# Token layer's first product in fp32 instead of three fp32r products, with x copied by a DMA

**Profiler page.** The page is one execution under the profiler, slowest core; times in us unless marked ns, Lnnn a source line. Parts: engine busy times, 40 slices in busy tenths (PEclk is TensorE's granted clock), DMA queues, the critical chain, the costliest instruction groups (busy, mean ns, idle before and its releaser), DMA issues.

```text
span 848.9 us, 15131 instructions
## 1 busy us (share of the span) xinstructions
PE 824.3 (97%) x5656; PEld 669.5 (79%) x5656; DVE 422.5 (50%) x829; ACT 412.5 (49%) x914; POOL 265.7 (31%) x202
## 2 busy tenths in 40 slices
PE   8999999999999998899999999999999999999998
PEld 4666776767777766788888888888899989898996
DVE  6897878787877774501211211211214819156380
ACT  4887887877878785211211201211114737355461
POOL 0062415142332323470200100120291726428170
PEclk9999999999999999999999999999999999999999
DMA  9311111111111114000000000000320010100101
GB/s 266 111 48 47 48 48 46 46 46 46 46 46 46 50 16 149 1 1 0 1 1 1 0 1 1 1 0 1 128 71 2 1 51 1 45 17 0 49 0 62
DMA packets 20906, 32.70 MB, mean 39 GB/s; under 512 B 4416, under 2 KB 11136, under 8 KB 20864
## 3 DMA queue, kind: packets, MB, share of 16 engines
q1 hardware_dynamic: 20864, 32.13, 11.7%
HBM read 27.41 MB, written 4.72 MB: 38 GB/s over the span
## 4 chain that ended last, share of the span: by engine, by line
PE 84%; DVE 6%; ACT 6%; issue 3%; POOL 0%; ACTq 0%; DVEq 0%; POOLq 0%
PE score L1203 17%; PE score L1318 12%; PE score L999 5%; PE out_t L1218 4%; PE turn_y L1218 4%; PE mixed L1218 4%; PE turn_x L1218 4%; DVE prob L858 4%; PE out_t L1303 4%; PE out_t L1094 4%; PE mixed L1146 3%; PE mixed L1094 3%; PE turn_y L1303 3%; PE mixed L1303 3%; PE turn_x L1303 3%
## 5 line engine op out<-in xcount | busy, mean ns | idle before, releaser
L921 DVE SCALAR_TENSOR_TENSOR h<-score,h 128x512 fp32r<-128x512 f32 (+1 forms) x60 | 38.3, 638 | 243.5 <-ACT h L693 243.5
L693 ACT ACTIVATE h<-score 128x512 fp32r<-128x512 f32 (+1 forms) x60 | 33.3, 555 | 250.5 <-PE score L1203 250.5
L841 DVE TENSOR_SCALAR_CACHE_REDUCE negs<-score,neg_scale 128x576 f32<-128x576 f32 x144 | 112.7, 816 | 58.7 <-PE score L999 34.0
L858 DVE SCALAR_TENSOR_TENSOR prob<-negs,thresh,exps 128x576 f32<-128x576 f32 x144 | 134.2, 964 | 0.3 <-ACT thresh L594 0.3
L591 ACT ACTIVATE exps<-negs,neg_max 128x576 f32<-128x576 f32 x144 | 104.6, 772 | 1.9 <-DVE negs L841 1.5
L999 PE MATMUL score<-qk 64*128 64x288 f32 x512 | 85.5, 434 | 1.6 <-DVE negs L841 1.0
L1203 PE MATMUL score<-uh,w1h 128*128 128x512 f32 (+1 forms) x240 | 86.9, 368 | 0.0
L1203 PE MATMUL score<-uh,w1l 128*128 128x512 f32 (+1 forms) x240 | 86.8, 368 | 0.0
L1203 PE MATMUL score<-ul,w1h 128*128 128x512 f32 (+1 forms) x240 | 86.8, 368 | 0.0
L559 POOL TENSOR_TENSOR zl<-z,zh 128x512 fp32r<-128x512 f32 x32 | 54.2, 1694 | 98.7 <-ACT zh_t L779 98.7
L999 PEld LDWEIGHTS score<-qk 64*128 64x128 f32 x512 | 46.9, 188 | 28.0 <-issue 13.1
(11 more groups left out here) (184 smaller groups left out, 2010.0 us busy)
## 6 DMA issues: line engine op xcount, KB each, us to landing
qk<-in_qk SPq DMA_DIRECT2D x16, 640.0 KB, 3.9
vm<-in_v SPq DMA_DIRECT2D x16, 320.0 KB, 4.2
result<-ostage SPq DMA_DIRECT2D x16, 256.0 KB, 2.1
w1f<-in_moe_w_ch SPq DMA_DIRECT2D x4, 768.0 KB, 10.8
w2f<-in_moe_w_ch SPq DMA_DIRECT2D x4, 768.0 KB, 7.4
wif<-in_moe_w_in SPq DMA_DIRECT2D x1, 2048.0 KB, 7.8
wof<-in_moe_w_out SPq DMA_DIRECT2D x8, 256.0 KB, 2.6
wt2f<-in_moe_w_tok SPq DMA_DIRECT2D x1, 576.0 KB, 9.4
```

The lines of the kernel that those rows point to most:

```text
L841: nc.vector.tensor_scalar(negs[:, i, h, :].rearrange("p (c s) -> p c s", c=2), raw_of[h], neg_scale[:, 0:1], None, ALU.mult, ALU.min, accu ...
L858: nc.vector.scalar_tensor_tensor(out=prob[:, i, h * S:(h + 1) * S], in0=negs[:, i, h, :], scalar=thresh[:, i, h:h + 1], in1=exps[i][:, h, ...
L921: nc.vector.scalar_tensor_tensor(out=h3[:, n % RING, 1, 0:w], in0=hidden_banks[n % 4][:, 0:w], scalar=0.0, in1=h3[:, n % RING, 0, 0:w].bit ...
```

**Old kernel.**

- median of 3 runs: 849.59 us (848.68 to 851.25)
- profiled execution, its own time: 850.66 us
- its span: 848.9 us
- granted TensorE clock, mean: 0.997
- busy in the span: PE, DVE, ACT, POOL: 97%, 50%, 49%, 31%
- chain that ended last: PE, DVE, ACT: 84%, 6%, 6%

**Computes.**

```python
# attention, per head
scores = scale * np.matmul(q, k.transpose(0, 1, 3, 2))
thresh = np.max(scores, axis=-1, keepdims=True) - tau
scores = np.where(scores >= thresh, scores, -1000000000.0)
attn = softmax(scores)                      # sum + 1e-9
x = np.matmul(attn, v)                      # -> (4, 576, 512)
# token and channel layer
xt = x.transpose(0, 2, 1)
h = np.maximum(xt @ w_tok1, 0.0) @ w_tok2   # w_tok1 576x256, w_tok2 256x576
u = x + h.transpose(0, 2, 1)
h2 = np.maximum(u @ w_ch1, 0.0) @ w_ch2
y = u + h2
# last layer: w_in 512x1024, three taps over tokens, gate, w_out 1024x512
h = np.maximum(y @ w_in, 0.0)
out = (h * sigmoid(conv3(h))) @ w_out
```

**Change tried.**

`mix_hidden` multiplies x and `w_tok1` as plain fp32: 5 matmuls in place of 15 per product. x of each pair is copied by a DMA on SyncE's queue from `x32` into `xs`, a buffer of two pairs. GpSimd no longer runs `split_x` nor `split_wt` for `w_tok1`; its split of `w_tok2` stays, and no longer comes behind them. The waits for `x_split` become waits for `x_copied`.

```diff
-    xh = x_parts.put("xh", [P, NT, 2 * P], F32R)
-    xl = x_parts.put("xl", [P, NT, 2 * P], F32R)
+    xs = x_pairs.put("xs", [P, NT, 2 * P])
...
-    wt1h = s1.put("wt1h", [P, NT, DT], F32R)
-    wt1l = s1.put("wt1l", [P, NT, DT], F32R)
+    wt1 = s1.put("wt1", [P, NT, DT])
...
+            def copy_x(at):
+                pair = at.g - 1
+                mine = slice((at.k - 1) % 2 * P, (at.k - 1) % 2 * P + P)
+                sp.wait_ge(x_done, pair + 1)
+                sp.wait_ge(short_x, pair + 1)
+                if at.hid:
+                    sp.wait_ge(tok_done, at.g - 1)
+                sp.dma_start(xs[:, :, mine], x32[:, :, :]).then_inc(x_copied, DMA)
...
                     load_v(g + 1, 1 - par)
+                if at.pv:
+                    copy_x(at)
...
-            def split_x(at):
-                pair = at.g - 1
-                mine = slice((at.k - 1) % 2 * P, (at.k - 1) % 2 * P + P)
-                pool.wait_ge(x_done, pair + 1)
-                pool.wait_ge(short_x, pair + 1)
-                if at.hid:
-                    pool.wait_ge(tok_done, at.g - 1)
-                pool.nop(nofuse=True)
-                copy(xh[:, :, mine], x32[:, :, :]).then_inc(xs_hi, 1)
-                pool.wait_ge(xs_hi, pair + 1)
-                pool.nop(nofuse=True)
-                nc.gpsimd.tensor_tensor(xl[:, :, mine], x32[:, :, :], xh[:, :, mine].bitcast(F32), ALU.subtract) \
-                    .then_inc(x_split, 1)
...
-            pool.wait_ge(set_once, 2)
-            def split_wt(kts):
-
-                pool.wait_ge(s_done, 2 * NT)
-                pool.wait_ge(wt_loaded, 3 * DMA)
-                for kt in kts:
-                    split_weight(wt1h[:, kt, :], wt1l[:, kt, :], wt1f[:, kt, :], wt_split)
-
             def body(at):
                 g, k = at.g, at.k
                 if at.mix:
                     add_u(g - 4)
                 for i in range(KT if at.hid else 0):
                     rest_of_token(at, i)
-                if at.pv:
-                    split_x(at)
                 if at.mix:
                     add_u(g - 3)
-                if k == 1:
-                    split_wt(range(NT))
                 if k == 2:
+                    pool.wait_ge(wt_loaded, 3 * DMA)
                     for kt in range(KT):
                         split_weight(wt2h[:, kt, :], wt2l[:, kt, :], wt2f[:, kt, :], wt_split)
...
-                n = 0
                 for kt in range(NT):
-                    for wt, x in ((wt1h, xh), (wt1l, xh), (wt1h, xl)):
-                        mm = nc.tensor.matmul(mixed[:, 0:2 * P], wt[:, kt, i * P:(i + 1) * P], x[:, kt, :],
-                                              start=(n == 0), stop=(n == 3 * NT - 1))
-                        n += 1
+                    mm = nc.tensor.matmul(mixed[:, 0:2 * P], wt1[:, kt, i * P:(i + 1) * P], xs[:, kt, :],
+                                          start=(kt == 0), stop=(kt == NT - 1))
                 mm.then_inc(tok_done, 1)
```

More of the change, by code:

```diff
@@ L92, in build @@
     W1_EARLY = 7
-    x_parts = Region(w1l_at - 2 * size([P, NT, 2 * P]))
-    xh = x_parts.put("xh", [P, NT, 2 * P], F32R)
-    xl = x_parts.put("xl", [P, NT, 2 * P], F32R)
-    assert x_parts.at == w1l_at and w1l_at - 2 * size([P, NT, 2 * P]) >= fixed.at + W1_EARLY * size([P, KM, P])
+    x_pairs = Region(w1l_at - size([P, NT, 2 * P]))
+    xs = x_pairs.put("xs", [P, NT, 2 * P])
+    assert x_pairs.at == w1l_at and w1l_at - size([P, NT, 2 * P]) >= fixed.at + W1_EARLY * size([P, KM, P])
     w2l_at = ch1.at
@@ L139, in build @@
     h1l = s1.put("h1l", [P, KT, 2 * P], F32R)
-    wt1h = s1.put("wt1h", [P, NT, DT], F32R)
-    wt1l_at = s1.at
-    wt1l = s1.put("wt1l", [P, NT, DT], F32R)
-    wt1f = nc.alloc_sbuf_tensor_at("wt1f", [P, NT, DT], F32, offset=wt1l_at)
+    wt1 = s1.put("wt1", [P, NT, DT])
     wt2h = s1.put("wt2h", [P, KT, S], F32R)
@@ L241, in build @@
         short_x = sem("short_x")
-        x_split = sem("x_split")
+        x_copied = sem("x_copied")
         xt_done = sem("xt_done")
@@ L373, in load_wt @@
             def load_wt():
-                sp.dma_start(wt1f[:, 0:FULL, :], w_tok1[0:MAIN, :].rearrange("(t p) n -> p t n", p=P)) \
+                sp.dma_start(wt1[:, 0:FULL, :], w_tok1[0:MAIN, :].rearrange("(t p) n -> p t n", p=P)) \
                     .then_inc(wt_loaded, DMA)
-                sp.dma_start(wt1f[0:TAIL, FULL, :], w_tok1[MAIN:S, :]).then_inc(wt_loaded, DMA)
+                sp.dma_start(wt1[0:TAIL, FULL, :], w_tok1[MAIN:S, :]).then_inc(wt_loaded, DMA)
                 sp.dma_start(wt2f[:, :, :], w_tok2.rearrange("(t p) n -> p t n", p=P)).then_inc(wt_loaded, DMA)
+            def copy_x(at):
[6 more added lines that the diff above has]
+                sp.dma_start(xs[:, :, mine], x32[:, :, :]).then_inc(x_copied, DMA)
             load_qk(0, 0)
@@ L457, in _ @@
             chunk_hi = sem("chunk_hi")
-            xs_hi = sem("xs_hi")
-            def split_x(at):
-                pair = at.g - 1
-                mine = slice((at.k - 1) % 2 * P, (at.k - 1) % 2 * P + P)
-                pool.wait_ge(x_done, pair + 1)
-                pool.wait_ge(short_x, pair + 1)
-                if at.hid:
-                    pool.wait_ge(tok_done, at.g - 1)
-                pool.nop(nofuse=True)
-                copy(xh[:, :, mine], x32[:, :, :]).then_inc(xs_hi, 1)
-                pool.wait_ge(xs_hi, pair + 1)
-                pool.nop(nofuse=True)
-                nc.gpsimd.tensor_tensor(xl[:, :, mine], x32[:, :, :], xh[:, :, mine].bitcast(F32), ALU.subtract) \
-                    .then_inc(x_split, 1)
             def split_w1(c, wait):
@@ L657, in normalise_short @@
                 if k >= 1:
-                    act.wait_ge(x_split, pair)
+                    act.wait_ge(x_copied, DMA * pair)
                 for h in range(2):
@@ L828, in _ @@
             nc.vector.memset(x32[TAIL:P, FULL, :], 0.0).then_inc(set_once, 1)
-            nc.vector.memset(wt1f[TAIL:P, FULL, :], 0.0).then_inc(set_once, 1)
+            nc.vector.memset(wt1[TAIL:P, FULL, :], 0.0).then_inc(set_once, 1)
             dve.wait_ge(tau_used, 2)
@@ L877, in normalise @@
                 if k >= 1:
-                    dve.wait_ge(x_split, pair)
+                    dve.wait_ge(x_copied, DMA * pair)
                     dve.wait_ge(xt_done, pair)
@@ L1132, in mix_hidden @@
                     if k == 3:
-                        pe.wait_ge(wt_split, NT + KT)
-                    pe.wait_ge(x_split, g - 1)
+                        pe.wait_ge(wt_loaded, 3 * DMA)
+                        pe.wait_ge(set_once, 2)
+                    pe.wait_ge(x_copied, DMA * (g - 1))
                     if k > PAIRS:
@@ L1154, in mix_out @@
                 if i == 0 and 0 in halves:
+                    if k == 4:
+                        pe.wait_ge(wt_split, KT)
                     pe.wait_ge(tok_lo, g - 2)
```

**Outcome.** Run time stayed within half a per cent, up by 0.38%.

The changed kernel takes 852.81 us (median of 10 runs, 852.13 to 854.82) against 850.18 us before (10 runs, 848.68 to 851.59). The ratio is 1.0038 with a 95% interval of 1.0026 to 1.0049: slower by 2.2 to 4.2 us. Forecast was 854.4 us, slower. The profiled execution took 854.82 us (span 853.0), the longest of its ten; the one before took 850.66 (span 848.9).

A forecast was written before the change was run, and what follows sets the result against it. It took TensorE to be on the chain through every body with a token product, VectorE in the first pairs. Terms +5.5, +1.5 and -2 us gave +5, about 854.4 us, 8 times in 10 between 850.3 and 857.5.

The forecast's parts named there:

- Product by row: Attention stage, TensorE: the 288-column fp32 row (0.48 us) scaled to 256 columns, five matmuls 2.13 us, 0.35 us more per product.
- All 16 on the path: Attention stage: all 16 token products taken as on the chain of waits, each counted whole, +5.5 us.
- GpSimd's relief: Token bodies: with x's split gone, w1h and w1l meet both masks; no gain, some 0.25 us lost in six bodies, +1.5 us.
- First pairs, -2 us: First pairs, VectorE on the chain: slowed masks return to the median, partly given back by w_tok2's earlier split, -2 us.
- the forecast's three terms: Longer products +5.5 us, GpSimd's work in six token bodies +1.5 us, first pairs -2 us; sum +5 us.
- The copy: DMA copy of x starts after the second product; x32 is written again only in the next body, so it hides.
- The way it could have been faster: w1 split meets masks less: 1.27 us back in six bodies, 3 us early, 844.5 us; faster by over 0.3%: chance 0.10.

**Why the prediction was right in its direction and range, and too high.**

**The main cause.** The kernel is slower because one token product takes TensorE 2.16 us as five fp32 matmuls where it took 1.78 us as fifteen fp32r matmuls, 16 times, on the path. With one tile left out, so that a product took 1.73 us and everything else of the change stayed, the kernel took 849.56 us, ratio 0.9997 (0.9986 to 1.0008) to the kernel before: the slowdown was gone.

**Product by row.** The forecast scaled the fp32 product of 288 columns (0.48 us) to 256 and got 2.13 us; the chain shows 2.16. The size was right: +0.38 us instead of +0.35.

**All 16 on the path: the step that failed.** The forecast counted each product whole, +5.5 us. A token body has two products. In the six token bodies of the steady part the two are 0.76 us longer together, and a stretch of two pairs takes only 0.41 us more (40.50 against 40.09), some 2.5 us in all and not 4.6. With the tile left out two pairs took 0.43 us less, and not the 0.86 that left the two products. The first product of a body counts whole, the second only in part. ScalarE has two exponentials and a threshold to do before it can drain the second product from its PSUM bank, so the drain starts 2.69 to 2.70 us after the product's start whether that product takes 1.73, 1.78 or 2.16 us. GpSimd works on what is drained, and the masks follow scores that come after the product's end; so with a longer product GpSimd's work lies earlier against the masks and slows them less. GpSimd's split of `w_ch1` starts 2.01 us after the end of the long product and 2.43 us after that of the shortened one, and the first mask takes 0.87 us with the long product and 1.30 with the short one. With that split moved to the even bodies TensorE itself waited for the drain, and shortening both products by 0.86 us together brought 0.51 us. Both ways out hang on the same drain.

**GpSimd's relief.** The forecast booked no gain in the token bodies, because the `w_ch1` split would move onto the masks, but a loss of 0.25 us each, +1.5 us. The move came: the lower part of `w_ch1` is now split where the lower part of x was. The loss did not. In the middle four of the six token bodies the time from the end of the second product to the transposes that wait for the masks behind it was 5.90 us before and is 5.57 in the changed kernel. With the splits of x and `w_tok1` put back it was 5.69, so with the long product their removal won some 0.12 us each; with the product shortened to 1.73 us it was 6.00, so with a product of about the old length their removal cost 0.1. The two terms of the forecast do not add, since how hard GpSimd's work hits the masks depends on how long the product is. Putting the splits back cost 3.0 us by medians (855.80 against 852.81) and 1.6 to 2.1 us by executions at a mean granted clock of 1.000. The traces place 1.7 us: 0.8 in the token bodies and 0.9 in the first pairs.

**First pairs, -2 us.** By the traces in which the clock had not fallen there it was about -1 us: the first token product started at 77.43 us without the splits of x and `w_tok1` (in the kernel with the tile left out, the same up to there) and at 78.38 with them put back. In the profiled executions of the changed kernel and the kernel before it started at 78.48 and 80.19 us, each behind a stretch at a lower granted clock (0.71 from 30 to 35 us and 0.66 from 65 to 70 us). The split of `w_tok2`, and with it the first part of that of `w_ch1`, moved to 25 to 33 us and met masks there; the forecast had said so of `w_tok2`. Timeline of the changed kernel, VectorE:

```profile
26.56 1.49 DVE L839 SCALAR_TENSOR_TENSOR prob<-negs,thresh,exps 128x576 f32<-128x576 f32 x1
27.98 1.20 DVE L839 SCALAR_TENSOR_TENSOR prob<-negs,thresh,exps 128x576 f32<-128x576 f32 x1
```

These two masks took 0.76 and 0.82 us before.

**The sum as measured.** Steady part +2.5 us, the other four products, one at the start and three at the end of the stage, +1.5, first pairs about -1: +3.0 us, inside the measured 2.2 to 4.2. Set against the forecast's three terms, 5.5 should have been 4.0, 1.5 about 0, and -2 about -1. Errors of 3.0 us one way and 1 us the other partly cancelled, so that 854.4 us came as near as it did to 852.81 is in part luck. The forecast's own sums are also a little off: 16 times 0.35 is 5.6, and +5.0 on 849.59 us is 854.6. Two things are missing from +3.0. Behind the last product GpSimd forms the lower part of what was drained beside VectorE's split of `w_ch2`, which now comes later; it takes 0.83 to 1.25 us in the five kernels profiled with the late loads where it took 0.72 before, and TensorE waits for it. And the medians hold different shares of lowered clock: executions at 0.999 or 1.000 differ by about 3.6 us (848.3 to 849.0 before, 852.1 to 852.6 after), so about half a microsecond is placed nowhere.

**The copy.** It was called hidden and is: 2.8 us to landing, 13 us before `x32` is written again. Not foreseen was the queue: the `w_ch2` loads wait behind the last copies and start at 340.77 us for 320.03. Issuing them first left the time at 853.86 us (ratio 1.0045, 1.0027 to 1.0063), so it is no cause that the medians can show.

**The way it could have been faster**, 844.5 us, assumed that 1.27 us would come back in each token body, since a mask took 2.08 us for 0.81. When the `w_ch1` split was taken out of those bodies the masks did fall to 0.81, but the same work in the next body slowed two masks to 1.66 and 1.81 us, and the kernel took 856.62 us. These masks had been off the chain and were now on it for 3.34 us.

**Contention, seen.** The masks read two SBUF tensors; the operation in front of them, which reads PSUM, stays at 0.81 to 0.82 us while GpSimd forms the upper part of `w_ch1` beside it. The Trainium skill, "GPSIMD Engine Reference", Specifications, says that GpSimd's SBUF interfaces are shared with VectorE and that VectorE instructions with two SBUF inputs contend. By that rule the trace agrees: in the kernel before, a mask takes 2.08 us for 0.81 while GpSimd forms the lower part of x.

**What to carry to other kernels.**

A longer operation on the busiest engine costs its whole extra time only if what follows waits for its end; measure, for each consumer, the distance from the operation's start as well as from its end, because a consumer that is late for reasons of its own takes part of the extra time for nothing. When work is removed from a helper engine, follow what slides into its place: here the next split hit the same masks. And plain fp32 costs TensorE about a fifth more than three fp32r terms at this width (2.16 against 1.78 us). Here the splits that it saved were worth 1.6 to 2.1 us at equal clock, less than the longer products cost; whether it pays where the splits are on the path was not tried.

**What the runs showed of the hardware.**

The 15 fp32r matmuls of 256 columns take 1.78 us, 0.119 us each; the plain fp32 matmul of the same width takes 0.43 us, 3.6 times one of them and 1.2 times the three that it replaces.

The spread of the runs is mostly TensorE's clock. Executions of the changed kernel with a mean granted clock of 1.000 took 852.1 to 852.6 us, those with 0.995 or 0.996 took 854.8; before, 0.999 and 1.000 went with 848.3 to 849.0 us and 0.995 with 851.3 to 851.6. Where it falls changes from run to run. In the profiled execution after (windows of the timeline: busy us of PE, PEld, DVE, ACT, POOL, then clock, DMA share and GB/s):

```profile
25.00:30.00 5.00, 3.22 (x30) 1.90 (x28) 4.96 (x12) 2.83 (x10) 4.77 (x4) 0.95 0.08 31
30.00:35.00 5.00, 5.00 (x39) 2.86 (x40) 3.70 (x9) 2.57 (x5) 2.87 (x3) 0.71 0.00 0
```

TensorE was idle for 1.8 of 5 us, waiting for masks that the splits of `w_ch1` and `w_tok2` slowed (0.9 of 5 us in the kernel before), and then ran a good part of the next 5 us at the lower of its two levels (1.2 for 2.4 GHz). The four groups of products by v there took 3.5 us on the chain, 2.1 before. The Trainium skill, "TensorE: Matmul & The Clock Gate", What's actually happening, calls the throttled state the default that activity releases, and this stretch agrees: the clock fell after the idle time and was back at 1.00 when TensorE had been busy again. The kernel with the tile left out does the same up to there and was idle for 1.6 us in that stretch, and its clock stayed at 1.00. So a slowed mask can cost more than its own delay, in some executions and not in others.
